# Token-mixing MLP: the third batch's load queued before the last stores, and ScalarE's weight-load requests moved ahead of its rounding of the next batch

**Profile.** The page is one execution under the profiler, slowest core; times in us unless marked ns, Lnnn a source line. Parts: engine busy times, 40 slices in busy tenths (PEclk is TensorE's granted clock), DMA queues, the critical chain, the costliest instruction groups (busy, mean ns, idle before and its releaser), DMA issues.

```text
span 1044.1 us, 18154 instructions
## 1 busy us (share of the span) xinstructions
PE 1015.0 (97%) x7731; PEld 906.6 (87%) x7731; DVE 399.8 (38%) x701; ACT 276.8 (27%) x566; POOL 190.0 (18%) x159
## 2 busy tenths in 40 slices
PE   7999999978999999999999999999999999999998
PEld 5999898967989999999899999767889898989897
DVE  5697878854452231322222213435112212121211
ACT  5765555624111111111111112244111111111110
POOL 2552726368730000000000000054000000000000
PEclk9999999989999999999999999999999999999999
DMA  5322232235501000010010120685101010101000
GB/s 172 97 83 63 73 118 72 61 124 180 174 1 62 1 31 31 1 60 0 0 60 0 51 48 1 179 264 187 46 1 61 1 61 1 60 0 60 0 31 30
DMA packets 47793, 66.40 MB, mean 64 GB/s; under 512 B 22448, under 2 KB 23536, under 8 KB 47600
## 3 DMA queue, kind: packets, MB, share of 16 engines
q1 hardware_dynamic: 46000, 59.16, 18.1%
q10 hardware_dynamic: 1728, 6.29, 1.8%
HBM read 46.57 MB, written 18.87 MB: 63 GB/s over the span
## 4 chain that ended last, share of the span: by engine, by line
PE 89%; DVE 4%; POOL 2%; DMA 2%; ACT 1%; issue 1%; ACTq 0%; SPq 0%; DVEq 0%; POOLq 0%
PE mlp_hid L944 11%; PE mlp_hid L946 11%; PE mlp_y L959 11%; PE mlp_y L960 11%; PE mlp_hid L945 11%; PE mlp_y L958 11%; PE num L322 3%; PE kv L308 3%; PE proj L279 2%; PE four L328 2%; PE proj L281 1%; PE proj L280 1%; PE mlp_turn_in L929 1%; PE four L331 1%; DMA mlp_w_raw<-in_w_mlp 1%; PE four L330 1%
## 5 line engine op out<-in xcount | busy, mean ns | idle before, releaser
L1052 DVE SCALAR_TENSOR_TENSOR mlp_h_lo<-mlp_hid,mlp_h_hi 128x384 fp32r<-128x384 f32 x168 | 93.6, 557 | 459.6 <-ACT mlp_h_hi L986 459.6
L944 PE MATMUL mlp_hid<-mlp_ut_hi,mlp_w_hi 128*128 128x384 f32 x672 | 229.3, 341 | 2.7 <-POOL mlp_w_lo L900 1.8
L946 PE MATMUL mlp_hid<-mlp_ut_hi,mlp_w_lo 128*128 128x384 f32 x672 | 226.5, 337 | 0.0
L945 PE MATMUL mlp_hid<-mlp_ut_lo,mlp_w_hi 128*128 128x384 f32 x672 | 225.5, 336 | 0.0
L986 ACT ACTIVATE mlp_h_hi<-mlp_hid 128x384 fp32r<-128x384 f32 x168 | 82.7, 492 | 525.8 <-PE mlp_hid L946 525.7
L960 PE MATMUL mlp_y<-mlp_w_hi,mlp_h_lo 128*128 128x512 f32 x504 | 199.4, 396 | 0.0
L959 PE MATMUL mlp_y<-mlp_w_lo,mlp_h_hi 128*128 128x512 f32 x504 | 198.9, 395 | 0.0
L958 PE MATMUL mlp_y<-mlp_w_hi,mlp_h_hi 128*128 128x512 f32 x504 | 197.1, 391 | 1.4 <-DVE mlp_h_lo L1052 1.4
L900 POOL TENSOR_TENSOR mlp_w_lo<-mlp_w_raw,mlp_w_hi 128x1024 fp32r<-128x1024 f32 x28 | 67.7, 2434 | 410.3 <-DVE tok_x_lo L1278 394.8
L944 PEld LDWEIGHTS mlp_hid<-mlp_ut_hi,mlp_w_hi 128*128 128x128 f32 x672 | 126.3, 188 | 9.1 <-issue 2.2
L945 PEld LDWEIGHTS mlp_hid<-mlp_ut_lo,mlp_w_hi 128*128 128x128 f32 x672 | 126.3, 188 | 5.4
(11 more groups left out here) (138 smaller groups left out, 1163.3 us busy)
## 6 DMA issues: line engine op xcount, KB each, us to landing
mlp_u<-u_scratch SPq DMA_DIRECT2D x12, 768.0 KB, 4.6
mlp_w_raw<-in_w_mlp SPq DMA_DIRECT2D x16, 512.0 KB, 4.0
mlp_w_raw<-in_w_mlp ACTq DMA_DIRECT2D x12, 512.0 KB, 5.3
v<-in_v SPq DMA_DIRECT2D x16, 320.0 KB, 3.7
qk<-in_kT SPq DMA_DIRECT2D x16, 288.0 KB, 4.1
qk<-in_qT SPq DMA_DIRECT2D x16, 288.0 KB, 4.1
u_scratch<-x_all SPq DMA_DIRECT2D x4, 1152.0 KB, 6.4
x_scratch<-mlp_u SPq DMA_DIRECT2D x5, 768.0 KB, 3.6
```

Source lines behind the costliest of these rows:

```text
L944: nc.tensor.matmul(out, w_hi[:, j, col], hi, start=(c == 0), stop=False)
L945: nc.tensor.matmul(out, w_hi[:, j, col], lo, start=False, stop=False)
L946: last = nc.tensor.matmul(out, w_lo[:, nf - 1 - j, col], hi, start=False, stop=(c == DC - 1))
L1052: nc.vector.scalar_tensor_tensor(out=h_lo[:, j % 2, :], in0=hid[j % 2][:, 0:BT], scalar=0.0, in1=h_hi[:, j % 2, :], op0=ALU.max, op1=ALU.s ...
```

**Timings so far.**

| | before |
|---|---|
| time, median of 3 | 1045.71 us (1045.53 to 1045.85) |
| the profiled execution's own time | 1045.85 us |
| its span | 1044.1 us |
| TensorE matmul busy | 1015.0 us, 97% |
| VectorE, ScalarE, GpSimd busy | 399.8, 276.8, 190.0 us |
| share of the chain that ended last | PE 89%, DVE 4%, POOL 2%, DMA 2%, ACT 1% |

**Task.**

```python
def _moe2_ref(x, w_tok1, w_tok2, w_ch1, w_ch2):        # x: (4, 576, 512)
    xt = x.transpose(0, 2, 1)
    h = np.maximum(xt @ w_tok1, 0.0) @ w_tok2          # 576 -> 256 -> 576 over the tokens
    u = x + h.transpose(0, 2, 1)
    h2 = np.maximum(u @ w_ch1, 0.0) @ w_ch2            # second channel MLP, 512 -> 1536 -> 512
    return (u + h2).astype(np.float32)
```

**Modification.** Two moves of program order, with no work added or removed. On SyncE the load of batch 2 is issued directly behind the load of batch 1, before the last three stores of `mlp1` and the wait for them; it stood behind that wait. On ScalarE the requests for `mlp2`'s weights (`ahead`) are issued before the rounding of the next batch (`act_split`), where they stood behind it.

```diff
@@ -1206,9 +1206,9 @@
     def sync_low(sp):
         sp.dma_start(w2[:, :, :], dram["w_tok2"].rearrange("(c p) s -> p c s", p=128)).then_inc(w2_loaded, 16)
         sp_load(sp, 1)
+        sp_load(sp, 2)
 
     def sync(sp, before_last):
-        sp_load(sp, 2)
         sp_store(sp, 0)
         sp_load(sp, 3)
         sp_store(sp, 1)
@@ -1308,9 +1308,9 @@
         nc.scalar.copy(w2_hi[:, :, :], w2[:, :, :]).then_inc(w_rounded, 1)
         for b in range(B):
             act_hidden(act, b)
+            ahead(act, b)
             if b + 1 < B:
                 act_split(act, b + 1)
-            ahead(act, b)
             behind(act, b)
```

**Forecast.** The prediction took TensorE to bound the token MLP and summed 7.3 + 1.3 - 4.0 + 1.1 = 5.7 us slower, 1051.4 us, 8 in 10 between 1047.2 and 1055.5.

**After the run.** The kernel now needs 0.83% more time.

| | before | after |
|---|---|---|
| time, median of 4 | 1045.78 us (1045.53 to 1045.91) | 1054.40 us (1052.93 to 1055.88) |
| ratio | | 1.0083, 95% interval 1.0065 to 1.0100 |
| the profiled execution's own time, and its span | 1045.85, 1044.1 us | 1054.29, 1052.5 us |
| TensorE matmul busy | 1015.0 us (97%) | 1013.7 us (96%) |
| shares of the chain that ended last: PE, DVE, POOL | 89%, 4%, 2% | 87%, 5%, 5% |

The kernel is slower by 0.83%, about 8.6 us. TensorE's work is unchanged; the token MLP's stretch in the two profiled executions is 9.30 us longer, and it began 0.85 us earlier.

A forecast was written before the change was run, and what follows sets the result against it.

The forecast's parts named there:

- The stores queue behind the load: SyncE's queue: first MLP's last stores stand behind 1152 KB more, some 4 us, so the wait for them ends near 674.7.
- Plus 7.3 us for the fourth tile of batch 0: Token MLP, batch 0: ScalarE's rounding waits for stores and four requests, so TensorE's fourth tile starts near 678.9, not 671.7.
- Plus 1.3 us for the lowered clock: TensorE, batch 0: matmuls after the idle time run at a lowered clock, costing about 1.3 us.
- Minus 4.0 us at batch 1: TensorE's 2.55 us idle at batch 1 and about 1.4 us of half clock go away, saving 4.0 us.
- the first reason named: Batch 1's wait goes because the load of x_two is out of the weights' way; the alternative was TensorE simply coming later.
- At batch 2 the delay should just fit: Token MLP, batch 2: the delay was expected to fit, with no term for it in the sum.
- 1.1 us had been forecast: Batch 3: requests wait for GpSimd, casts' results come about 2.6 us later, of which some 1.1 us reaches TensorE.
- The strongest counter-case: Stores long landed when ScalarE reaches the requests; casts lose nothing, little but batch 1's 4.0 us changes: about 1042.5 us; faster 0.07.

**Why the prediction was right.**

The kernel became 8.6 us slower (1045.78 to 1054.40 us, ratio 1.0083 with a 95% interval of 1.0065 to 1.0100), where 5.7 us slower, 1051.4 us, was forecast with a range of 1047.2 to 1055.5. Direction and mechanism were right. Three terms were too small, and one that was put at nothing was 1.35 us; all four errors go the same way, so the total was short (their sum is 3.1 us, the forecast missed by 2.9) and owes nothing to errors that cancel.

**The main cause, shown.** ScalarE's in-order program now stands at a wait for the first MLP's last three stores, with batch 1's rounding behind it, and those stores stand in SyncE's queue behind a 1152 KB load. VectorE's in-order program has two remainders of batch 1 ahead of the first token tile of batch 0, so TensorE, which needs a free output bank for its fourth tile, stood idle for 8.2 us. A gap of this size needs both moves: with ScalarE's move alone it was 3.4 us and the kernel 0.45% slower (1048.77 us); with the load's move alone there was no such gap, and the kernel was 0.31% slower (1047.04 us) by another one, which the changed kernel does not have. That the two together cost more than their sum is shown by the token MLP's length in the traces (2.3 and 1.7 us alone, 9.3 us together) and not by the times (0.45% and 0.31% alone, 0.83% together). With the wait for the stores ahead of the rounding but the four requests behind it the gap was still 6.2 us; the requests themselves are 2.0 of the 8.2 us. They bought nothing for it: in the kernel before, the first request also left the moment the stores had landed (670.45 us), while the casts ahead of it were still running.

**The stores queue behind the load: right.** They were forecast to land near 674.7 us; seen at 674.2, in an execution whose token MLP began 0.85 us earlier. From the start of that stage the delay was 4.6 us, against some 4 us worked out from the bytes and the rate. With the stores issued ahead of the load, and the load right behind them, they landed after 8.8 us rather than 13.5, and the gap shrank to 3.1 us (1049.78 us). The Trainium skill, "DMA: Bandwidth & Descriptors", section "Queues, rings and completion order", says that each DMA engine consumes the descriptors of one ring in order, though a completion need not follow that order; these landings agree with the first half.

**Plus 7.3 us for the fourth tile of batch 0: right in kind, short by 0.7.** Counted from the start of the stage, that tile began 8.0 us later: 4.6 us for the stores, 1.9 us for the four requests ahead of the casts (1.6 had been forecast), and 1.5 us by which the old casts, at 668.99, had been ahead of the stores' landing at 670.45. The gap itself measured 8.2 us.

**Plus 1.3 us for the lowered clock: too small.** Eleven matmuls started 0.43 us apart instead of 0.23, 2.1 us in all. The forecast was about the 1.4 us seen behind the old 2.55 us gap. The Trainium skill, "TensorE: Matmul & The Clock Gate", section "What's actually happening", says that the gate lets half the pulses through after idleness; the granted clock of 0.50 between 675 and 683 us in the trace after, its 1.2 GHz level, agrees.

**Minus 4.0 us at batch 1: right, but not for the first reason named.** TensorE's old 2.55 us gap in batch 1, behind a late weight chunk, was to go with its half clock, and it did. It went because TensorE came later, not because the load of batch 2 was out of the weights' way: it was gone as well with ScalarE's move alone, where that load stood in its old place. With the load's move alone the weights were asked for 4.1 us later, the last chunk's cast began at 684.26 us against 684.47, and the gap grew from 2.55 to 3.29 us. So the early load by itself bought nothing.

**"At batch 2 the delay should just fit": the step that failed.** The rounding of batch 2 now stands behind requests that wait for GpSimd, and that wait was put at nothing. It did not fit: TensorE lost 1.35 us there, as it did one batch later, where 1.1 us had been forecast. GpSimd's group of four started at 686.85 us, right behind the last remainder of batch 1 (done at 686.70), for which it waits by the program, and took 9.47 us; the last request, the first cast, two remainders and one tile need 3.1 us more. That makes 12.7 us, and TensorE's fourth tile was due after 11.4. With the requests for the later groups behind the rounding again both small gaps were gone in the trace (78.60 us for the stage against 82.05, of which 2.7 us are these gaps), but the times did not resolve the difference (1.0081 against 1.0083).

**The strongest counter-case, 1042.5 us if the stores were long landed: refuted.** Even without the early load (ScalarE's move alone) the stores landed at 670.9 us, and TensorE stood idle for 3.4 us in batch 0.

**What stays open.** The profile's ledger adds to 9.05 of the 9.30 us by which the token MLP grew. Differences of 2 to 3 us between variants that the profiled executions show are at the edge of what the repeated times resolve, since the variants' runs spread over 1.3 to 3 us. The lengths of the stage are compared with one profiled execution of the kernel before, which took 1045.85 us, while the runs before that stood beside the variants had medians of 1044.33 and 1044.99 us. With ScalarE's move alone the stage grew by 2.3 us and the median by 4.4 us, and the difference is not explained.

**What to carry to other kernels.**

Moving a request earlier in an engine's program also moves its wait: ask what stands behind that wait, and what the next engine has, in its own order, behind the result. Here a 1152 KB load put ahead of 768 KB of stores delayed everything that waited for the stores by 4.6 us, and requests put ahead of casts left no earlier than from behind them: they had been going out while the casts ran. Issue what others wait for first, and a large prefetch right behind it; and before pulling a wait forward, compare when it ends with when the work behind it could begin.

**What the runs showed of the hardware that was not expected.**

The length of the half-clock stretch did not follow the length of the gap. After gaps of 2.55, 3.08, 3.29, 3.67, 6.19, 8.02 and 8.23 us the clock was at half for about 7, 14, 14, 13, 8, 8 and 11 matmuls, and after one of 3.37 us it did not fall at all. So gaps of nearly one length, 3.1 to 3.4 us, cost from nothing to 2.7 us more.

Two remainders of a batch on VectorE took 1.29 us where GpSimd stood still, but 2.63 us in the kernel before, where GpSimd was running. Timeline, VectorE, of the kernel before, then of the one after:
```profile
705.59 0.69 DVE L1283 SCALAR_TENSOR_TENSOR tok_h_lo<-tok_hid,tok_h_hi 128x512 fp32r<-128x512 f32 x1 [0.61 <-ACT tok_h_hi L1272]
706.19 2.63 DVE L1278 TENSOR_TENSOR tok_x_lo<-tok_x_zero,tok_x_hi 96x512 fp32r<-96x512 f32 x2
```
```profile
715.97 1.29 DVE L1278 TENSOR_TENSOR tok_x_lo<-tok_x_zero,tok_x_hi 96x512 fp32r<-96x512 f32 x2 [2.56 <-ACT tok_x_hi L1266]
```
Of the 2.63 us the first remainder has 2.03 and the second 0.68 (they overlap a little), and the first ended 0.55 us after GpSimd's group did (at 707.67). The same happened in batch 2 before (the first began at 687.25 and took 1.33 us; GpSimd ended at 688.02) and with the load's move alone (it began at 687.04 and took 2.63 us; GpSimd ended at 689.12): each time it ended about 0.55 us after GpSimd. So it looks as if it was held until GpSimd had finished, rather than slowed. The remainder of the hidden layer, which reads one of its inputs from PSUM (where TensorE leaves its results) and not from SBUF, took the same 0.69 us beside a running GpSimd (at 705.59) as without one. The Trainium skill, "GPSIMD Engine Reference", section "8. Key points", says that GpSimd shares its SBUF interfaces with VectorE, with contention for VectorE instructions in a 2-port mode or with two SBUF inputs; the rows agree with the second case. In the changed kernel the remainders of batches 2 and 3 come after GpSimd's group and take 1.29 us, so a part of the delay was given back.
